# RWKV attention and two MLP layers on one core: the second layer's derived weights made in every pair of tiles instead of once and parked in DRAM

### What does this kernel compute?

```python
for t in range(S):                                  # B, H, S, D = 4, 8, 768, 48
    cur = einsum('bhd,bhe->bhde', u * k[t], v[t])
    y[t] = einsum('bhd,bhde->bhe', r[t], state + cur)
    state = w * state + einsum('bhd,bhe->bhde', k[t], v[t])
x = y as [3072 tokens, 384]
h = x @ w_in;  x = (h * sigmoid(1.702 * h)) @ w_out       # layer 1, 384 -> 2048 -> 384
h = x @ w_in2; out = (h * tanh(softplus(h))) @ w_out2     # layer 2, the same sizes
```

### Which lines change?

Nothing is parked. In each triple of each pair the raw weight blocks of the next triple are loaded into the places that are read as weights (and a few spare ones). GpSimd makes the 15 sums in place (`triple_sums`), ScalarE the rounded high parts (`row_high`, five rows of 384 columns) and VectorE the low parts (`row_low`). The down weights go through a ring of six: loaded raw, high part on ScalarE (`ring_high`), low part on GpSimd (`ring_low`), three per triple. GpSimd's and ScalarE's orders in layer 2 are rewritten around this, the next pair's input sums and factors among it; the weight rows are grouped anew, and TensorE waits by row and product instead of once in a triple. The work of the first triple is done in the last tile of layer 1. No matmul is added or taken away.

```diff
-            def load_raw(j):
-
-                if j:
-                    sp.wait_ge(made_done, sums_through(4 * j - 1))
+            def load_single(p):
+
+                sp.dma_start(single_raw[:, DM:WIDE], wts_d[LAYER_OF[p], LEFT, :, 0, :]).then_inc(single_in, 16)
+
+            def load_triple(q):
+
+                p, j = divmod(q, TRIPLES)
+                of = wts_d[LAYER_OF[p], 3 * j:3 * j + 3, :, 0, :]
+                sp.dma_start(w_row(q, 2, triple_raw)[:, DM:DM + 2 * P], of[2, :, P:3 * P]).then_inc(w_raw_in, 16)
+                sp.dma_start(w_row(q, 2, triple_raw)[:, DM + 2 * P:DM + 3 * P], of[1, :, P:2 * P]).then_inc(w_raw_in, 16)
+                if q == 0:
+                    sp.dma_start(w_first[:, 0:DM], of[0]).then_inc(w_raw_in, 16)
+                    sp.dma_start(w_first[:, DM:2 * DM], of[1]).then_inc(w_raw_in, 16)
+                    sp.dma_start(w_first[:, 2 * DM:2 * DM + P], of[2, :, 0:P]).then_inc(w_raw_in, 32)
                 else:
-                    sp.wait_ge(ds_done, B)
-                    sp.wait_ge(win_ready, SLOTS)
-                    sp.wait_ge(wout_ready, SLOTS - 2)
-                f0, f1 = (3 * j, 3 * j + 3) if j < TRIPLES else (LEFT, NF)
-                sp.dma_start(raw_group[:, 0:(f1 - f0) * DM].rearrange("p (f n) -> p f n", n=DM),
-                             wts_d[1, f0:f1, :, 0, :].rearrange("f p n -> p f n")).then_inc(raw_in, 16)
...
-            def park_chunks(n):
-
-                for k in chunks_after(n):
-                    sp.wait_ge(park_lo, k + 1)
-                    sp.dma_start(park[row_of(k)], result[result_of(k)]).then_inc(parked[result_of(k)], 16)
-                    if k + 2 < CHUNKS and sum_index(k + 2) is None:
-                        load_chunk(k + 2)
...
+            def load_triple(q):
+
+                p, j = divmod(q, TRIPLES)
+                of = wts_d[LAYER_OF[p], 3 * j:3 * j + 3, :, 0, :]
+                sp.dma_start(w_row(q, 2, triple_raw)[:, DM:DM + 2 * P], of[2, :, P:3 * P]).then_inc(w_raw_in, 16)
+                sp.dma_start(w_row(q, 2, triple_raw)[:, DM + 2 * P:DM + 3 * P], of[1, :, P:2 * P]).then_inc(w_raw_in, 16)
+                if q == 0:
+                    sp.dma_start(w_first[:, 0:DM], of[0]).then_inc(w_raw_in, 16)
+                    sp.dma_start(w_first[:, DM:2 * DM], of[1]).then_inc(w_raw_in, 16)
+                    sp.dma_start(w_first[:, 2 * DM:2 * DM + P], of[2, :, 0:P]).then_inc(w_raw_in, 32)
                 else:
-                    sp.wait_ge(ds_done, B)
-                    sp.wait_ge(win_ready, SLOTS)
-                    sp.wait_ge(wout_ready, SLOTS - 2)
-                f0, f1 = (3 * j, 3 * j + 3) if j < TRIPLES else (LEFT, NF)
-                sp.dma_start(raw_group[:, 0:(f1 - f0) * DM].rearrange("p (f n) -> p f n", n=DM),
-                             wts_d[1, f0:f1, :, 0, :].rearrange("f p n -> p f n")).then_inc(raw_in, 16)
-
-            def load_chunk(k):
-
-                e, r = load_index(k), result_of(k)
-                to = chunk_source(k)
-                if uses(k):
-                    sp.wait_ge(parked[r], 16 * uses(k))
-                if e == 0:
-                    sp.dma_start(to, wts_d[1, LEFT, :, 0, :]).then_inc(chunk_in[r], 16)
-                elif e <= TRIPLES:
-                    f = 3 * (e - 1)
-                    sp.dma_start(to[:, 0:2 * P], wts_d[1, f + 2, :, 0, P:3 * P]).then_inc(chunk_in[r], 16)
-                    sp.dma_start(to[:, 2 * P:3 * P], wts_d[1, f + 1, :, 0, P:2 * P]).then_inc(chunk_in[r], 16)
-                else:
-                    m = e - 1 - TRIPLES
-                    sp.dma_start(to, wts_d[1, m - 1 if m else LEFT, :, 1, :]).then_inc(chunk_in[r], 16)
-
-            def park_chunks(n):
-
-                for k in chunks_after(n):
-                    sp.wait_ge(park_lo, k + 1)
-                    sp.dma_start(park[row_of(k)], result[result_of(k)]).then_inc(parked[result_of(k)], 16)
-                    if k + 2 < CHUNKS and sum_index(k + 2) is None:
-                        load_chunk(k + 2)
-
-            def load_single():
-
-                sp.dma_start(single.bitcast(F32).rearrange("p (c n) -> p c n", c=2), park[0:2].rearrange("c p n -> p c n")).then_inc(single_in, 16)
-
-            def load_triple(q, c0, c1):
-
-                row = 2 + 5 * (q % TRIPLES)
-                sp.dma_start(f32(triple[q % 2][:, c0 * WIDE:c1 * WIDE]).rearrange("p (c n) -> p c n", n=WIDE),
-                             park[row + c0:row + c1].rearrange("c p n -> p c n")).then_inc(triple_in[q % 2], 16)
+                    sp.dma_start(w_parts[1], of[1, :, 0:2 * P]).then_inc(w_raw_in, 16)
+                    sp.dma_start(w_parts[2], of[1, :, 2 * P:3 * P]).then_inc(w_raw_in, 16)
+                    sp.dma_start(w_parts[3], of[2, :, 0:P]).then_inc(w_raw_in, 16)
+                    sp.dma_start(w_parts[0], of[0]).then_inc(w_raw_in, 16)
...
             def load_ring(m):
 
-                sp.dma_start(f32(ring[m % RING]), park[2 + 5 * TRIPLES + m % NF]).then_inc(ring_in[m % RING], 16)
+                layer, f = ring_index(m)
+                sp.dma_start(ring_raw[m % RING][:, DM:WIDE], wts_d[layer, f, :, 1, :]).then_inc(ring_in[m % RING], 16)
...
+            def combine(out, a, b, op, after=None):
+
+                if after is not None:
+                    pool.wait_ge(w_made, after)
+                pool.tensor_tensor(out, a, b, op).then_inc(w_made, 1)
...
+            def triple_sums(q):
+
+                pool.wait_ge(w_raw_in, 96 * (q + 1))
+                n = made_before(q)
+                w, g = (lambda i: w_raw(q, i)), (lambda f, k: w_given(q, f, k))
+                place_free(q, 0)
+                combine(w(4), g(1, 0), g(1, 2), ALU.add)
+                combine(w(7), g(2, 1), g(2, 0), ALU.subtract)
+                combine(w(8), w(4), g(2, 2), ALU.add, n + 1)
+                combine(w(7), w(7), w(8), ALU.subtract, n + 3)
+                place_free(q, 1)
+                combine(w(5), g(0, 2), g(2, 2), ALU.add)
+                combine(w(6), w(5), g(1, 1), ALU.subtract, n + 5)
+                combine(w(1), w(5), g(1, 0), ALU.add)
+                place_free(q, 3)
+                combine(w(10), w(5), g(0, 0), ALU.add)
+                combine(w(14), w(10), g(2, 0), ALU.add, n + 8)
+                combine(w(0), w(14), g(2, 1), ALU.subtract, n + 9)
+                place_free(q, 4)
+                combine(w(3), w(5), g(0, 1), ALU.subtract)
+                combine(w(12), g(1, 1), g(1, 2), ALU.subtract)
+                combine(w(11), g(0, 1), w(0), ALU.subtract, n + 10)
+                combine(w(12), w(12), g(2, 2), ALU.subtract, n + 12)
+                combine(w(11), w(11), g(1, 1), ALU.subtract, n + 13)
+
+            def ring_low(m):
+
+                pool.wait_ge(ring_hi, m + 1)
+                to = ring[m % RING][:, DM:WIDE]
+                pool.tensor_tensor(to, ring_raw[m % RING][:, DM:WIDE], f32(ring[m % RING][:, 0:DM]), ALU.subtract).then_inc(ring_lo, 1)
...
             wide_sums(0)
             last_sums(0, 10, 13)
-            for r in range(13):
+            for r in range(5):
                 factor_lo(0, r)
+            single_sums(0)
+            for r in range(5, 10):
+                factor_lo(0, r)
+            triple_sums(0)
             last_sums(0, 13, FACTORS)
-            for r in range(13, FACTORS):
+            for m in range(3):
+                ring_low(m)
+            for r in range(10, FACTORS):
                 factor_lo(0, r)
-            for p in range(1, PAIRS):
-                wide_sums(p)
-                for r in IN_TURN[0:5]:
-                    factor_lo(p, r)
-                last_sums(p, 10, FACTORS)
-                for r in IN_TURN[5:]:
-                    factor_lo(p, r)
+            ring_low(3)
+            there = 4
+            for q in range(PAIRS * TRIPLES):
+                p, j = divmod(q, TRIPLES)
+                more = p + 1 < PAIRS
+                if j == TRIPLES - 1 and more:
+                    last_sums(p + 1, 10, 13)
+                    single_sums(p + 1)
+                if q + 1 < PAIRS * TRIPLES:
+                    triple_sums(q + 1)
+                if j == TRIPLES - 1 and more:
+                    last_sums(p + 1, 13, FACTORS)
+                while there <= min(NF * p + 3 * j + RING, NF * PAIRS - 1):
+                    ring_low(there)
+                    there += 1
+                if j == TRIPLES - 3 and more:
+                    wide_sums(p + 1)
+                if j == TRIPLES - 2 and more:
+                    for r in IN_TURN[0:5]:
+                        factor_lo(p + 1, r)
+                if j == TRIPLES - 1 and more:
+                    for r in IN_TURN[5:]:
+                        factor_lo(p + 1, r)
...
+            def single_high_w(p):
+
+                act.wait_ge(single_in, 16 * (p + 1))
+                act.activation(single[:, 0:DM], single_raw[:, DM:WIDE], ACT.Copy).then_inc(w_hi, 1)
+                act.wait_ge(w_made, (2 + 15 * TRIPLES) * p + 2)
```

(224 more changed lines are left out.)

92 lines of the change are left out of this document (24 added, 68 removed).

### Where does the old version spend its time?

One profiled execution on the slowest core, in us unless ns is written; L12 is line 12 of the kernel. 1 busy time (PEld: TensorE's weight loads), 2 busy tenths in 40 slices (PEclk: granted clock), 3 DMA queues, 4 the chain that ended last, 5 costly groups with the idle time before them and its releaser, 6 DMA issues.

```text
span 833.8 us, 16168 instructions
## 1 busy us (share of the span) xinstructions
PE 825.6 (99%) x6355; PEld 687.2 (82%) x6355; DVE 381.5 (46%) x639; ACT 369.2 (44%) x677; POOL 304.7 (37%) x313
## 2 busy tenths in 40 slices
PE   8999999999999999999999999999999999999998
PEld 7998888888888888888888888888888888888886
DVE  7755255444543544542111344455444456444445
ACT  4643333343334333333443454466454456444543
POOL 6879617535453542220951310036800056100000
PEclk9999999999999999999999999999999999999999
DMA  8565334645554565551135044433464334344401
GB/s 264 180 209 135 105 96 144 206 146 172 155 164 161 161 187 179 147 155 55 38 98 187 20 156 147 152 136 111 153 226 152 133 133 164 139 152 138 146 20 75
DMA packets 65740, 118.76 MB, mean 142 GB/s; under 512 B 8161, under 2 KB 38242, under 8 KB 65666
## 3 DMA queue, kind: packets, MB, share of 16 engines
q1 hardware_dynamic: 65136, 117.54, 44.0%
q10 hardware_dynamic: 530, 0.20, 0.1%
HBM read 88.02 MB, written 21.63 MB: 131 GB/s over the span
## 4 chain that ended last, share of the span: by engine, by line
PE 95%; DVE 2%; POOL 1%; issue 1%; DMA 1%; SPq 0%; ACT 0%; DVEq 0%; POOLq 0%
PE h L1821 24%; PE acc L1849 23%; PE h L1896 20%; PE acc L1971 11%; PE pair L1971 8%; PE a_bank L1971 4%; PE pair L1738 1%; PE pair L1709 1%; PE a_bank L1652 1%; DMA arena<-in_rk 1%; PE a_bank L1751 1%; DVE xs_raw L1557 0%; POOL arena L845 0%; PE pair L1751 0%; PE a_bank L1675 0%
## 5 line engine op out<-in xcount | busy, mean ns | idle before, releaser
L1821 PE MATMUL h<-xs,win_hi 128*128 128x512 f32 (+1 forms) x636 | 173.9, 374 | 0.1
L1494 DVE TENSOR_TENSOR g_lo<-h,g_hi 128x512 fp32r<-128x512 f32 (+1 forms) x106 | 67.9, 640 | 218.7 <-ACT g_hi L1122 218.7
L1557 DVE TENSOR_TENSOR xs_raw<-xs_raw,h 128x512 f32<-128x512 f32 x120 | 79.8, 686 | 134.4 <-PE h L1896 132.6
L1821 PEld LDWEIGHTS h<-xs,win_hi 128*128 128x128 f32 x636 | 112.9, 188 | 21.2 <-issue 0.4
L1122 ACT ACTIVATE g_hi<-h 128x512 fp32r<-128x512 f32 (+1 forms) x106 | 59.2, 558 | 123.5 <-PE acc L1849 122.7
L1118 ACT ACTIVATE h<-h 128x512 f32<-128x512 f32 (+1 forms) x106 | 57.5, 543 | 101.0 <-PE h L1821 98.2
L845 POOL TENSOR_TENSOR arena<-arena 112x512 f32<-112x512 f32 x40 | 53.9, 1368 | 107.6 <-DMA arena<-in_rk 103.4
L1849 PE MATMUL acc<-g_hi,wout_hi 128*128 128x512 f32 (+1 forms) x318 | 85.0, 369 | 0.1
L1849 PE MATMUL acc<-g_lo,wout_hi 128*128 128x512 f32 (+1 forms) x318 | 84.9, 369 | 0.0
L1849 PE MATMUL acc<-g_hi,wout_lo 128*128 128x512 f32 (+1 forms) x318 | 84.9, 369 | 0.0
L1233 ACT ACTIVATE xs_raw<-h 128x512 f32<-128x512 f32 x82 | 49.1, 598 | 79.4 <-PE h L1896 77.0
(11 more groups left out here) (215 smaller groups left out, 1413.9 us busy)
## 6 DMA issues: line engine op xcount, KB each, us to landing
win_lo<-park SPq DMA_DIRECT2D x48, 384.0 KB, 3.4
park<-mid SPq DMA_DIRECT2D x43, 384.0 KB, 2.9
win_hi<-park SPq DMA_DIRECT2D x8, 1152.0 KB, 5.4
arena<-in_rk SPq DMA_DIRECT2D x46, 192.0 KB, 3.6
wout_hi<-park SPq DMA_DIRECT2D x7, 1152.0 KB, 5.4
mid<-in_wts SPq DMA_DIRECT2D x16, 384.0 KB, 7.1
win_hi<-park SPq DMA_DIRECT2D x8, 768.0 KB, 7.0
xs<-xt SPq DMA_DIRECT2D x117, 48.0 KB, 2.0
```

Of the source, the lines that this page charges most:

```text
L1494: dve.tensor_tensor(g_lo[:, g % 2, cols], h_cols(g), f32(g_hi[:, g % 2, cols]), ALU.subtract).then_inc(glo_done, 1)
L1557: dve.tensor_tensor(to, to, bank, op).then_inc(read, 1)
L1821: ins = pe.matmul(hb, w[:, f, kd, :], x_part(lo, par, kd)[:, c0:c1], start=i + kd == 0, stop=i == 2 and kd == KD - 1)
```

### How long did it take before?

| | before |
|---|---|
| median of 3 runs | 838.05 us (837.23 to 838.26) |
| profiled execution, span | 835.63 us, 833.8 us |
| TensorE matmul busy | 825.6 us (99%) |
| VectorE, ScalarE, GpSimd busy | 381.5, 369.2, 304.7 us |
| moved by DMA | 118.76 MB, HBM written 21.63 MB |
| granted TensorE clock, mean | 0.999 |

### What did the forecast say?

The prediction took TensorE to bound the kernel where the change acts, so the change could only add stalls: 3 and 4 us at each of two pair boundaries, 838 + 14 = 852 us, range 842 to 859.

### What happened to the run time?

The edit cost 3.0% of the run time.

The kernel after takes 863.57 us (median of 4 runs, 862.94 to 863.92) against 838.15 us before (4 runs, 837.23 to 838.85): ratio 1.0303, 95% interval 1.0285 to 1.0321. It is 25.4 us slower. The two profiled spans are 861.8 and 833.8 us.

What follows compares the result with a forecast made beforehand.

Steps and rivals of the forecast that it cites:

- TensorE bounds layer 2: Layer 2: TensorE is busy 40.00 of 40 us, so removing the parking that ran beside it gains nothing.
- In ordinary triples the new work fits: Ordinary triples of layer 2: five copies, 2.6 us, fit ScalarE's some 3 us between first and second gates; no stall.
- The fourth triple stalls by 3 us: Fourth triple of a pair: ScalarE's second gate ends near 17.8 us in, TensorE wants it at 15.0; stall 3 us.
- The fifth triple stalls by 4 us: Fifth triple: ScalarE's fourth Y copy waits behind GpSimd's work to near 13 us, TensorE wants it at 9.5; stall 4 us.
- Two pair boundaries give 14 us: Ends of pairs in layer 2: stalls of 3 and 4 us at each of two boundaries add 14 us to 838.
- an earlier start of the sums by 4 us: Pair boundaries, counter-case: if GpSimd reaches the input sums some 4 us earlier, slack absorbs all and time stays 838 us.
- The slack: Pair boundaries: spare time said to absorb all the stalls if GpSimd reaches the sums some 4 us earlier, leaving 838 us.

### Why was the prediction wrong?

The prediction was 852 us (842 to 859); the kernel takes 863.57 us. The direction and the place were right, the size was not: 25.4 us instead of 14.

**Main cause.** At the end of each of the first two pairs of tiles, GpSimd has the next pair's input sums, the low parts of its "factors" (those sums, split in two) and the next triple's weight sums to make at once, beside VectorE's low parts of the weights. In the order given they come too late, and the two engines slow each other; TensorE waits for them, directly or through ScalarE, and then runs for a time at half clock. TensorE ended 54 and 61 matmuls fewer in the two stretches around those ends, 26.2 us, and none fewer in ordinary triples. With the next pair's input sums left out on GpSimd, and all weight work kept in the changed order, the kernel takes 844.23 us: 18.4 of the 25.4 us are gone. The kernel before made these sums too, without the weight work, and TensorE waited 0.4 us in all in layer 2.

**TensorE bounds layer 2, so the removed DRAM traffic and parking give nothing: right.** HBM writes fell from 21.63 to 4.72 MB, and no stage became faster.

**In ordinary triples the new work fits: right.** From 470 to 530 us there are 265 matmuls against 264 before, at full clock, with 36.25 instead of 27.75 us on ScalarE and 28.63 instead of 10.59 us on GpSimd.

**The fourth triple stalls by 3 us, since GpSimd starts the input sums only behind the last ring part and ScalarE waits with two copies ahead of the second gate: right.** (A ring part is the low part of a block of down weights.) TensorE waited 2.87 us in both boundaries. ScalarE stood 3.38 and 0.85 us in front of GpSimd's weight blocks, and GpSimd had been idle for 8.55 us ahead of that ring part. With the input sums moved in front of it, this wait was gone.

**The fifth triple stalls by 4 us at the copy of the fourth Y product: right.** The waits were 4.21 and 3.67 us, with ScalarE waiting 5.00 us for the single block's sums in the first.

**The sum, "Two pair boundaries give 14 us": the step that failed.** The four stalls measure 13.6 us, but the sum held nothing for what follows a stall, nor for the two engines slowing each other. Of the 26.2 us in these stretches, the stalls (13.6), the half clock (6.2) and the waits of the second point below (4.4) make 24.2; the last 2.0 us are not assigned.

- The granted clock fell to half (1.2 GHz) behind the long stalls, for some 3.4, 3.4 and 5.9 us of work, which lost some 6.2 us: a block of three matmuls took 1.28 us there instead of 0.68. By the Trainium skill ("TensorE: Matmul & The Clock Gate", Part 1) a gate passes one of two rates, 1.2 or 2.4 GHz, by how busy the engine has been; the windows at 0.50 and 1.00 agree.
- Waits for VectorE (2.1 us) and for the factors of the next pair (2.3 us) came behind the stalls. The prediction had no term for either; it priced GpSimd's operations at 1.29 us, and beside VectorE such a factor takes up to 1.7 us.
- VectorE's own added work was left out of the sum. Its rows' low parts take 0.55 us alone and up to 1.6 us beside GpSimd. How much that can weigh is seen with GpSimd's order mended: there the kernel takes 855.86 us, and 842.83 us once these low parts, and TensorE's wait for them, are left out.
- 1.75 us more are lost in layer 1, most of it in one wait of 1.6 us that ends at 137.6 us and that the profile puts down to nothing, behind a burst of small attention matmuls; before, it is not there. Five of the six other kernels made from the kernel after have it in their profiled execution (1.3 to 1.6 us). The sixth, which differs only in layer 2, where five factors were moved ahead, does not, with the same work in layer 1. So the added work does not always bring it. What makes it was not tried, and it stays open.

**That an earlier start of the sums by 4 us would leave the time at 838 us: wrong.** With the sums started 9 us earlier, the kernel took 859.16 us, as the waits of 3.7 us in the fifth triples stayed, and with the first five factors moved ahead as well, 855.86 us. Both stalls were gone in the latter, and a wait of 3.2 us for one of the factors made in the last triple, with half clock behind it, stood in each boundary instead. With the ten factors of the last triple moved ahead too it took 850.09 us. The slack that I had read from each engine alone did not exist for both together.

### What carries over to other kernels?

A stretch where a next stage's preparation meets a per-step task is to be costed by itself, engine by engine in program order, and with the durations that two engines show when they run together, not alone. A stall on a full TensorE of three to four microseconds has to be priced with the half clock behind it, here about half as much again as the stalls themselves. When a reordering removes one wait, look for the next consumer of the same engine before counting the gain: here 14 us of stalls removed gave 6.5 us back.

### What did the runs show that I had not expected?

Leaving out either of two pieces of work almost closed the gap: taking some 14 us of GpSimd's work from each boundary (13 operations from 1.29 to 0.23 us) left 7.0 us, and, with GpSimd's order mended, taking only VectorE's five short subtractions per triple (and the two of the single block) left 5.6 us. GpSimd and VectorE are tied: a subtraction with both inputs in SBUF went from 0.55 to 1.6 us, while one with an input in PSUM stayed at 0.67 us beside the same GpSimd work.

The clock does not fall at one length of wait. Behind a wait of 2.87 us that ended at 558.17 us it stayed at full speed; behind one of 2.87 us that ended at 691.71 us, in the same execution, it went to half (0.71 and 0.50 in the next two windows of 2 us).
